# Two tokens of one attention tap on GpSimd, and two in place of three tokens of another on ScalarE

### Which function is being tuned?

```python
w = np.exp(weight_gen - max); w = w / (w.sum(-1, keepdims=True) + 1e-09)   # (B, S, 8, 7)
x_unf = x_pad[:, idx, :].reshape(B, S, 7, 8, 24)                           # token s and the 6 before it
x = np.einsum('bshk,bskhg->bshg', w, x_unf).reshape(B * S, 192)
h = x @ w_in1;  r = np.maximum(h, 0.0);  x = (r * r) @ w_out1
h = x @ w_in2;  out = (h * (1.0 / (1.0 + np.exp(-1.702 * h)))) @ w_out2
```

### Which lines change?

GpSimd, which had nothing to do between clearing the window's first rows and two copies to `xin`, makes tokens 2 and 3 of tap 4 (`POOLED`) in 16 products, one per token and head. VectorE makes only tokens 0 and 1 of that tap. ScalarE begins with token 2 of tap 5 in place of token 1, so it makes 16 products in place of 24, and VectorE makes tokens 0 and 1 of that tap in place of token 0 alone. TensorE turns tap 4 after tap 1 and before tap 5, behind a wait for GpSimd.

```diff
@@ -182,6 +182,7 @@
         own_in = [sem(f"own_in{h}") for h in range(2)]
         term_done = sem("term_done")
         scaled = sem("scaled")
+        pooled = sem("pooled")
         piece_in = [sem(f"piece_in{k}") for k in range(6)]
         out_done = sem("out_done")
         consts = sem("consts")
@@ -338,8 +339,11 @@
 
         HALF_TERMS = ((0, TG // 2), (TG // 2, TG))
         SCALED = K - 2
-        SCALED_FROM = 1
-        TURNED = [k for k in reversed(range(1, K)) if k != SCALED] + [SCALED]
+        SCALED_FROM = 2
+        POOLED = K - 3
+        POOLED_FROM = 2
+        TURNED = [k for k in reversed(range(1, K)) if k not in (SCALED, POOLED)] + [POOLED, SCALED]
+        BY_VECTOR = {SCALED: SCALED_FROM, POOLED: POOLED_FROM}
         STEPS = 2 * K - 2
         STEPS_1 = STEPS - 1
         SHUFFLES = 16 * 24
@@ -476,6 +480,16 @@
             nc.gpsimd.memset(window[0:1, 0:PAD, :], 0.0).then_inc(zeroed, 1)
             nc.gpsimd.memset(window[HALF:HALF + 1, 0:PAD, :], 0.0).then_inc(zeroed, 1)
             pool.wait_ge(zeroed, 2)
+            pool.wait_ge(softmax_done, 1)
+            for half in own_in:
+                pool.wait_ge(half, 16)
+            for t in range(POOLED_FROM, TG):
+                for h in range(H):
+                    cols = slice(h * G, h * G + G)
+                    at = t * LOGITS + h * K + POOLED
+                    last = nc.gpsimd.tensor_scalar_mul(TERMS_0[POOLED][:, t * D + h * G:t * D + h * G + G],
+                                                       window[:, POOLED + t, cols], probs[:, at:at + 1])
+            last.then_inc(pooled, 1)
             lead = xin[GELU]
             pool.wait_ge(half_twin, 1)
             nc.gpsimd.tensor_copy(half_of(lead[0:HALF, X_REST, :], 0),
@@ -846,7 +860,7 @@
                 if k == K - 2 - NEAR:
                     dve.wait_ge(far_in, 16 * 4)
                 to = TERMS_0[k].rearrange("p (t d) -> p t d", t=TG)
-                for t0, t1 in HALF_TERMS if k == 0 else ((0, SCALED_FROM if k == SCALED else TG),):
+                for t0, t1 in HALF_TERMS if k == 0 else ((0, BY_VECTOR.get(k, TG)),):
                     attention_mul(nc.vector, 0, k, to[:, t0:t1, :], 0, t0, t1).then_inc(term_done, 1)
             lo_piece(0)
             for s in opening():
@@ -1188,6 +1202,8 @@
                     pe.wait_ge(term_done, K - k)
                     if k == SCALED:
                         pe.wait_ge(scaled, 1)
+                    if k == POOLED:
+                        pe.wait_ge(pooled, 1)
                     turn_term(TERMS_0[k], 0, TG, first_term=m == 0)
                 for h, (t0, t1) in enumerate(HALF_TERMS):
                     pe.wait_ge(term_done, K + h)
```

### What does the profiler show before the change?

The page is one execution under the profiler, slowest core; times in us unless marked ns, Lnnn a source line. Parts: engine busy times, 40 slices in busy tenths (PEclk is TensorE's granted clock), DMA queues, the critical chain, the costliest instruction groups (busy, mean ns, idle before and its releaser), DMA issues.

```text
span 1122.1 us, 25699 instructions
## 1 busy us (share of the span) xinstructions
PE 1117.3 (100%) x9995; PEld 961.4 (86%) x9995; DVE 720.0 (64%) x879; ACT 674.3 (60%) x746; POOL 3.7 (0%) x11
## 2 busy tenths in 40 slices
PE   9999999999999999999999999999999999999999
PEld 7888888888888888888888888888888888888889
DVE  7895684846758467584665847658475684845433
ACT  8865656656565555666556665565654656656574
POOL 1000000000000000000000000000000000000000
PEclk9999999999999999999999999999999999999999
DMA  6411101010010100101001010010101101000001
GB/s 199 153 63 27 36 7 45 14 49 14 6 43 14 49 14 9 43 11 49 14 11 44 8 49 14 13 44 7 47 14 28 33 6 45 14 14 15 1 6 26
DMA packets 79233, 36.49 MB, mean 33 GB/s; under 512 B 58156, under 2 KB 75948, under 8 KB 79080
## 3 DMA queue, kind: packets, MB, share of 16 engines
q1 hardware_dynamic: 78458, 35.45, 11.8%
q10 hardware_dynamic: 750, 0.70, 0.2%
HBM read 24.30 MB, written 6.29 MB: 27 GB/s over the span
## 4 chain that ended last, share of the span: by engine, by line
PE 99%; DVE 0%; DMA 0%; issue 0%; ACT 0%; SPq 0%; DVEq 0%
PE hidden L1043 40%; PE acc L1062 20%; PE acc L1054 20%; PE acc L1058 10%; PE hidden L1047 5%; PE acc L1129 1%; PE hidden L1118 1%; DMA window<-x 0%; PE acc L976 0%; PE acc L1204 0%; PE hidden L907 0%; DVE gate L332 0%; PE acc L1173 0%; PE hidden L1122 0%; DVE term L332 0%
## 5 line engine op out<-in xcount | busy, mean ns | idle before, releaser
L1043 PE MATMUL hidden<-xin,win 64*128 64x512 f32 x3968 | 683.8, 386 | 0.3 <-ACT first L561 0.3
L1054 PE MATMUL acc<-g_hi,wout 64*128 64x512 f32 x1984 | 528.8, 386 | 0.0
L1043 PEld LDWEIGHTS hidden<-xin,win 64*128 64x128 f32 x3968 | 471.6, 184 | 65.0 <-DVE wout L321 0.7
L753 DVE TENSOR_TENSOR g_lo<-gate,g_hi 128x1024 fp32r<-128x1024 f32 x255 | 312.2, 1224 | 231.7 <-ACT g_hi L578 226.6
L1054 PEld LDWEIGHTS acc<-g_hi,wout 64*128 64x128 f32 x1984 | 365.0, 184 | 32.2
L1062 PE MATMUL acc<-g_lo,wout 64*128 64x512 f32 x992 | 304.2, 386 | 0.0
L1058 PE MATMUL acc<-g_lo,wout 64*128 64x512 f32 x992 | 304.2, 386 | 0.0
L1062 PE MATMUL acc<-g_hi,wout 64*128 64x512 f32 x992 | 303.9, 386 | 0.0
L561 ACT ACTIVATE first<-hidden 128x1024 f32<-128x1024 f32 x128 | 131.3, 1026 | 200.0 <-PE hidden L1043 199.5
L574 ACT ACTIVATE gate<-hidden 128x1024 f32<-128x1024 f32 x128 | 131.1, 1024 | 187.3 <-PE hidden L1043 174.9
L1058 PEld LDWEIGHTS acc<-g_lo,wout 64*128 64x128 f32 x992 | 182.5, 184 | 16.4 <-DVE g_lo L753 0.4
(11 more groups left out here) (116 smaller groups left out, 436.1 us busy)
## 6 DMA issues: line engine op xcount, KB each, us to landing
window<-x SPq DMA_DIRECT2D x14, 960.0 KB, 4.8
out<-work SPq DMA_DIRECT2D x360, 16.0 KB, 1.4
raw<-term SPq DMA_DIRECT2D x336, 16.0 KB, 1.8
work<-moe_w_out SPq DMA_DIRECT2D x8, 384.0 KB, 4.0
probs<-weight_gen SPq DMA_DIRECT2D x1, 1568.0 KB, 8.6
work<-moe_w_in SPq DMA_DIRECT2D x3, 512.0 KB, 4.8
work<-moe_w_in SPq DMA_DIRECT2D x5, 256.0 KB, 4.6
work<-moe_w_in SPq DMA_DIRECT2D x7, 128.0 KB, 3.5
```

Source lines behind the costliest of these rows:

```text
L753: nc.vector.tensor_tensor(g_lo[:, s.k, :], gate[:, s.k, :], g_hi[:, s.k, :], ALU.subtract).then_inc(g_ready, 1)
L1043: return nc.tensor.matmul(hidden[:, s.k, chunk, :], w[rows, wi, odd if place else even], xt[rows, xi, :], start=start, stop=stop)
L1054: return nc.tensor.matmul(acc[b.acc][:, 0, :], wo[rows, 2 * b.j + c, wcols], g_hi[rows, b.k, c * N:(c + 1) * N], start=start, stop=False)
```

### What were the times without the change?

| what | value |
|---|---|
| median of 3 runs | 1124.32 us |
| profiled execution, its own time | 1123.94 us |
| its span in the profile | 1122.1 us |
| TensorE matmul busy | 1117.3 us (100%) |
| VectorE busy | 720.0 us (64%) |
| ScalarE busy | 674.3 us (60%) |
| GpSimd busy | 3.7 us (0%), 11 instructions |
| granted TensorE clock, mean | 1.0 of full speed |

### Did it help?

| | before | after |
|---|---|---|
| median, same chip | 1124.23 us (4 runs) | 1130.87 us (4 runs, 1130.67 to 1131.36) |
| profiled execution, its span | 1122.1 us | 1128.9 us |
| GpSimd busy | 3.7 us | 13.4 us |

The account below looks back on a forecast made before the run. The prediction took group 0's turning at the start as the bound, VectorE first, TensorE setting the pace at its end. 0.58 us for the moved turn less 0.15 us gave 0.4 us later: 1124.7 us, range 1124.1 to 1127.2.

Parts of the forecast that it names:

- GpSimd would be done near 9.4 us, in time: Group 0 at the start: GpSimd's 16 products, 0.2 us each, from 6.1 us end near 9.4 us, needed by about 11.2 us.
- Mutual holding-off: GpSimd's SBUF reads and VectorE's two-SBUF-operand products block each other; some seven products left near 12.8 us; 1127.4 us; chance a quarter.
- TensorE's pace of 0.58 us a term: End of group 0's turning: TensorE turns three terms, 48 products, unbroken in 1.73 us, 0.58 us a term.
- The moved turn less VectorE's saving, 0.4 us: Tap 4 turned behind tap 1 adds 0.58 us before tap 0; VectorE's fewer products save about 0.15 us; 0.4 us later.
- ScalarE's saving: Group 0: ScalarE's 24 products become 16, some 1.7 us less, but it wasn't waited for last, so nothing gained.

### Why was the prediction wrong?

The main cause of the 6.6 us is that GpSimd's 16 products can hardly get at SBUF while VectorE multiplies two SBUF operands. With VectorE's weights read from PSUM, and GpSimd's code untouched, the kernel took 1125.66 us in place of 1130.87 us: 5.2 us. The second cause is TensorE's clock: with dummy products in the idle stretch that tap 4's turn had left, on top of that, it took 1124.54 us, another 1.1 us. The last 0.4 us over the kernel before (1124.15 us on that chip; the interval of the ratio, 0.9994 to 1.0014, includes no difference) fits the turn of tap 4, moved behind tap 1: four terms are turned in 2.21 us there, where three took 1.73 us.

- **GpSimd would be done near 9.4 us, in time.** This is the step that failed. It was worked out from GpSimd's operations that ran with no VectorE instruction on two SBUF operands beside them. Its unit, 0.2 us a product, was too small as well: with VectorE's weights in PSUM a product took 0.34 us, 0.31 us from start to start, and the sixteen ended at 11.1 us. That alone would still have been in time: in the kernel with VectorE's weights in PSUM and dummy products, at full clock, TensorE had turned tap 1 at 11.4 us. Beside VectorE's products on two SBUF operands a product took up to 1.4 us, and the sixteenth ended at 16.1 us.
- **Mutual holding-off was named, but priced at 1127.4 us with a chance of a quarter.** The mechanism was right in the main, the chance and the size were not. I left seven products over when VectorE runs dry; it was eleven. Five were finished by 12.66 us, and eleven more at 0.31 us end at 16.1 us, as measured, where the forecast had about 14.0 us. With the 1.1 us of the slow clock, which it left out, that is nearly all of the distance from 1127.4 to 1130.87 us. Nor was it evenly mutual: VectorE's 128x768 product took 954 ns beside GpSimd and 950 ns before, so nearly the whole delay fell on GpSimd. Once VectorE began a product 0.2 us late, at 9.15 us, just as a GpSimd product ended (9.16 us); with dummy products on TensorE and GpSimd just as slow it did not. The Trainium skill, SBUF — State Buffer, "Who interferes with whom", says that a VectorE instruction with two SBUF inputs contends with a GpSimd instruction that reads SBUF. This trace agrees (up to 1.4 us against 0.34 us a product). The same section of the Trainium skill says that issue order decides who blocks. These rows do not bear that out: GpSimd's first product began at 6.40 us and ended at 7.82 us, and VectorE began two products in between, at 7.14 and 7.60 us.
- **TensorE's pace of 0.58 us a term.** Taken from a stretch at full clock and carried over to one with the clock at 0.5, where a term took 0.94 us (2.83 us for three). In the kernel as changed that fall came at the end of the long wait for GpSimd: the clock was 1.00 from 13.5 to 14.5 us and 0.50 from 16.2 us. But the new order brings one by itself. The prediction saw that tap 4's turn had stood in an idle stretch, but not that taking it out leaves TensorE idle for a whole microsecond, after which the rows show the lower clock: with GpSimd's products left out, four terms took 3.52 us and the kernel 1125.73 us. That term was missing from the sum.
- **The moved turn less VectorE's saving, 0.4 us.** Nothing measured contradicts it, but that 0.4 us remained with the two causes removed (1124.54 against 1124.15 us) is in part luck. The moved turn cost 0.48 us where 0.58 us was forecast. VectorE's saving was 0.18 us, counted from its first product to that of tap 1 (3.57 us in the kernel with dummy products alone, 3.75 us before), where 0.15 us was forecast. In the kernel with the 0.4 us, though, the copy of the weights to PSUM used that saving up.
- **ScalarE's saving is worth nothing.** This held. Its products took 1.6 us less (3.4 us in place of 5.0 us), and none of the five kernels with 16 of them was faster than the kernel before; in none does ScalarE's product stand on the chain in front of the turns.

Not settled: why in some executions of a kernel with the new order the clock doesn't fall. With VectorE's weights in PSUM two of ten executions had a mean clock of 1.000 and took 1124.61 and 1124.70 us; the other eight, at 0.998, took 1124.91 to 1125.90 us.

### What carries over to other kernels?

Before work is handed to an idle GpSimd, look at what VectorE does in the same stretch: if its instructions have two SBUF operands, GpSimd's cost is not its own duration but is set by VectorE's instructions, one small operation at a time (1.1 to 1.4 us each here in place of 0.34 us). Whether fewer, larger operations would fare better was not run. One of VectorE's operands in PSUM took the whole delay away here, at 944 ns a product in place of 954 ns. And a piece of TensorE work in an idle stretch is not only free but can hold the clock (five dummy products in the stretch left empty were worth 1.1 us): who moves it should look at the granted clock of the stretch that it leaves, and price what follows at the lower level.

### What did the runs show of the hardware beyond the forecast?

The holding-off was almost one-sided: GpSimd's 128x24 product went from 0.34 us to as much as 1.42 us, VectorE's 128x768 product stayed at 0.95 us, and one start of VectorE's came 0.2 us late. Its slow products ended where VectorE passed from one instruction to the next, though not at every such place: in the kernel with dummy products alone the five of them ended at 7.62, 8.96, 10.70, 11.65 and 12.34 us, each 0.2 us after VectorE began an instruction (7.41, 8.75, 10.50, 11.44 us) or stopped (12.12 us). And TensorE's clock was already at 0.5 some 7 us before the long wait ended, after one microsecond of idleness between two terms; in the long wait itself, with no product at all, the rows show it back at 1.00 from 13.0 to 15.5 us, and at 0.50 again from 16.2 us, when the turns resumed.
